# First half's product of gated units and folded weight as seven block products in two groups

## What was changed

For half 0 the product with the folded weight is made in four more steps of the same kind as a gate step: the units are cut into blocks (with sums S1 to S4 made by GpSimd, split by ScalarE and VectorE) and the folded weight, kept unsplit as `wy` with block sums made by GpSimd, is split into the weight slots as gate weights are. The inner dimension is taken in two groups: units 0 and 1 after the fifth gate step, units 2 and 3 after the eighth (GATE_SEQ); the second group is added to the first in `x_raw`. Sums and splits of the tokens of half 1, made beside the product before, are made within the two steps of the second group. Half 1 keeps the plain product, from four blocks of `wy` that are split one in each pair of its gate steps. The diff, cut to its core:

```diff
@@ -66,11 +66,24 @@
...
     GATE_UNITS = B * FG
+    Y_BLOCKS = 4
+    GATE_SEQ = ((False, 0), (False, 1), (False, 2), (False, 3), (False, 4), (True, 0), (True, 1),
+                (False, 5), (False, 6), (False, 7), (True, 2), (True, 3)) \
+        + tuple((False, g) for g in range(GATE_STEPS, GATE_ALL))
+    STEPS_ALL = len(GATE_SEQ)
@@ -148,8 +166,10 @@
...
-        wp_hi = place("wp_hi", [P, FK, D], F32R)
-        wp_lo = place("wp_lo", [P, FK, D], F32R)
+        wy_hi_at, wy_lo_at = [cursor[0] + Y_T * Y_BLOCKS * BLK * 4], [cursor[0]]
+        wy = place("wy", [P, 8, Y_BLOCKS, BLK], F32)
+        wy_hi = place("wy_hi", [P, 4, Y_BLOCKS, BLK], F32R, wy_hi_at)
+        wy_lo = place("wy_lo", [P, 8, Y_BLOCKS, BLK], F32R, wy_lo_at)
...
+        def unit_parts(i):
+            return ((A11, a11, 0), (S3, xh_raw[:, 2, i % 2, :], 2), (S1, xh_raw[:, 0, i % 2, :], 1),
+                    (S2, xh_raw[:, 1, i % 2, :], 3), (A22, c22, 0), (A12, c12, 0), (S4, xh_raw[:, 3, i % 2, :], 4))
@@ -700,6 +733,8 @@
...
+                    if first and s:
+                        sum_wy(3)
...
                         pool.wait_ge(v_split, m + 2)
+                    if first and not s:
+                        sum_wy(2)
...
+            def sum_wy(q):
+                pool.wait_ge(wp_done, 6 if q < K2 else FK)
+                b11, b21, b22, b12 = (wy[:, n, q, :] for n in (Y_B11, Y_B21, Y_B22, Y_B12))
+                t3, t1_, t2, t4 = (wy[:, Y_T + n, q, :] for n in range(4))
+                held()
+                nc.gpsimd.tensor_tensor(t1_, b12, b11, ALU.subtract).then_inc(wy_made, 1)
+                nc.gpsimd.tensor_tensor(t3, b22, b12, ALU.subtract).then_inc(wy_made, 1)
+                pool.wait_ge(wy_made, 4 * q + 1)
+                held()
+                nc.gpsimd.tensor_tensor(t2, b22, t1_, ALU.subtract).then_inc(wy_made, 1)
+                pool.wait_ge(wy_made, 4 * q + 3)
+                held()
+                nc.gpsimd.tensor_tensor(t4, b21, t2, ALU.subtract).then_inc(wy_made, 1)
+                pool.wait_ge(wy_made, 4 * q + 4)
@@ -733,6 +786,9 @@
...
+            sum_wy(0)
+            sum_wy(1)
             attention(0, True, False)
             with pool.Fori(1, DK) as i:
                 attention(i, False, False, making=True)
@@ -761,21 +817,97 @@
...
+            def unit_sums(i):
+                s1, s2, s3, s4 = (xh_raw[:, n, i % 2, :] for n in range(4))
+                pool.wait_ge(ab22_done, i + 1)
+                pool.wait_ge(ab_done, 3 * i + 1)
+                held()
+                nc.gpsimd.tensor_tensor(s1, c21[:, :], c22[:, :], ALU.add).then_inc(hs_sum, 1)
+                pool.wait_ge(ab_done, 3 * i + 2)
+                held()
+                nc.gpsimd.tensor_tensor(s3, a11[:, :], c21[:, :], ALU.subtract).then_inc(hs_sum, 1)
+                pool.wait_ge(hs_sum, 4 * i + 1)
+                held()
+                nc.gpsimd.tensor_tensor(s2, s1, a11[:, :], ALU.subtract).then_inc(hs_sum, 1)
+                pool.wait_ge(hs_sum, 4 * i + 3)
+                pool.wait_ge(ab_done, 3 * i + 3)
+                held()
+                nc.gpsimd.tensor_tensor(s4, c12[:, :], s2, ALU.subtract).then_inc(hs_sum, 1)
...
+            def next_x_sums(n):
+                x = x_raw[:, 1, :, :]
+                low, high = slice(0, K2), slice(K2, DK)
+                if n == 0:
+                    pool.wait_ge(prod, N_PROD * (STEPS_0 - 2))
+                    nc.gpsimd.tensor_tensor(s_raw[:, 2, :, :], x[:, low, t0], x[:, low, t1], ALU.subtract).then_inc(xg_sum, 1)
+                elif n == 1:
+                    nc.gpsimd.tensor_tensor(s_raw[:, 0, :, :], x[:, low, t1], x[:, high, t1], ALU.add).then_inc(xg_sum, 1)
+                elif n == 2:
+                    pool.wait_ge(xg_sum, 2)
+                    held()
+                    nc.gpsimd.tensor_tensor(s_raw[:, 1, :, :], s_raw[:, 0, :, :], x[:, low, t0], ALU.subtract)\
+                        .then_inc(xg_sum, 1)
+                else:
+                    pool.wait_ge(xg_sum, 3)
+                    held()
+                    nc.gpsimd.tensor_tensor(s_raw[:, 3, :, :], x[:, high, t0], s_raw[:, 1, :, :], ALU.subtract)\
+                        .then_inc(xg_sum, 1)
+            def first_gates():
+                for step, (is_y, n) in enumerate(GATE_SEQ[:STEPS_0]):
+                    if is_y and n < K2:
+                        sum_kept(step, step % 2)
+                        last_quarter(step, y_place(n, True, t1))
+                    elif is_y:
+                        if n == K2:
+                            next_x_sums(0)
+                            next_x_sums(1)
+                        sum_kept(step, step % 2)
+                        if n == K2:
+                            next_x_sums(2)
+                        add_y(step, n)
+                        if n == K2:
+                            next_x_sums(3)
+                    elif n % 2 == 0:
+                        unit_first(step, n // 2, 0)
+                    else:
+                        unit_second(step, n // 2, 0)
+                        unit_sums(n // 2)
@@ -831,9 +963,14 @@
...
-            def wp_high(it):
+            def wp_copy(it):
                 act.wait_ge(wp_mm, it + 1)
-                nc.scalar.copy(wp_hi_f[:, bass.ds(it * D, D)], wp_bank(it)).then_inc(wp_hi_done, 1)
+                left = Y_B11 if it < FG else Y_B21
+                group, kt = (it % FG) // K2, it % K2
+                step = (Y_B12 if it < FG else Y_B22) - left
+                blocks = wy[:, left:left + step + 1:step, K2 * group:K2 * group + K2, kt * P:(kt + 1) * P]
+                nc.scalar.copy(blocks, wp_bank(it).rearrange("p (c j n) -> p c j n", c=2, n=P)).then_inc(wp_done, 1)
...
             def gate_high(g, lo, hi):
 
-                if g < GATE_ALL:
-                    act.wait_ge(w_loaded[g % RAWS], 64 * (g // RAWS) + 64)
-                    nc.scalar.copy(w_hi[g % SLOTS][:, lo:hi, :], w_raw[g % RAWS][:, lo:hi, :]).then_inc(w_hi_done, 1)
+                if g >= STEPS_ALL:
+                    return
+                is_y, n = GATE_SEQ[g]
+                if is_y:
+                    act.wait_ge(wy_made, 4 * n + 4)
+                    src = wy[:, lo:hi, n, :]
+                else:
+                    act.wait_ge(w_loaded[n % RAWS], 64 * (n // RAWS) + 64)
+                    src = w_raw[n % RAWS][:, lo:hi, :]
+                nc.scalar.copy(w_hi[g % SLOTS][:, lo:hi, :], src).then_inc(w_hi_done, 1)
@@ -977,11 +1121,71 @@
...
+            def unit_high(i):
+                for part, src, summed in unit_parts(i):
+                    if summed:
+                        act.wait_ge(hs_sum, 4 * i + summed)
+                    elif part == A22:
+                        act.wait_ge(ab22_done, i + 1)
+                    else:
+                        act.wait_ge(ab_done, 3 * i + (2 if part == A11 else 3))
+                    nc.scalar.copy(xh_hi[:, part, i % 2, :], src if summed else src[:, :]).then_inc(hs_hi_done, 1)
+            def next_x_high(lo, hi):
+                x = x_raw[:, 1, :, :]
+                low, high = slice(0, K2), slice(K2, DK)
+                for part, need, src in ((A11, 0, x[:, low, t0]), (S3, 1, s_raw[:, 2, :, :]), (S1, 2, s_raw[:, 0, :, :]),
+                                        (S2, 3, s_raw[:, 1, :, :]), (A22, 0, x[:, high, t1]), (A12, 0, x[:, high, t0]),
+                                        (S4, 4, s_raw[:, 3, :, :]))[lo:hi]:
+                    if need:
+                        act.wait_ge(xg_sum, need)
+                    else:
+                        act.wait_ge(prod, N_PROD * (STEPS_0 - 2))
+                    nc.scalar.copy(xc_hi[:, part, :, :], src).then_inc(xg_hi_done, 1)
+            def first_gates():
+                for step, (is_y, n) in enumerate(GATE_SEQ[:STEPS_0]):
+                    before_y, before = GATE_SEQ[step - 1] if step else (False, 1)
+                    if step:
+                        act.wait_ge(v_done, step - 1)
+                        keep(step, step % 2)
+                    if not before_y and before % 2 == 0:
+                        copy_a11(step - 1, before // 2)
+                    if not is_y and n % 2 == 0 and n:
+                        unit_high(n // 2 - 1)
+                    if is_y and n >= K2:
+                        next_x_high(*((0, 2), (3, 7))[n - K2])
+                    next_gate_first(step)
+                    next_gate_rest(step)
+                    if is_y and n < K2:
+                        act.wait_ge(prod, N_PROD * step + 6)
+                        nc.scalar.copy(y_place(n, False, t0), ps[4 * (step % 2) + BANK_A][:, 0:HALF]).then_inc(y_part_copied, 1)
+                    elif is_y and n == K2:
+                        next_x_high(2, 3)
+                    elif not is_y and n == GATE_STEPS - 1:
+                        unit_high(FG - 1)
+            def split_wy_high(n):
+                if n == 0:
+                    act.wait_ge(w_lo_done, 2 * (STEPS_0 - 1))
```

(183 more changed lines are left out.)

208 lines of the change are left out of this document (103 added, 105 removed).

## What the kernel has to compute

```python
# bucketed attention: B=2, H=8, S=768, head dim 64
q_bits, k_bits = (q @ proj > 0), (k @ proj > 0)          # 6 bits each; attend only where all bits agree
attn = softmax(where(q_bucket == k_bucket, q @ k.T / 8, -1e9))
x = (attn @ v).transpose(0, 2, 1, 3).reshape(1536, 512)
# gated layer, no nonlinearity: w1, w2 [512, 1024], w3 [1024, 1024], w_out [1024, 512]
h = (x @ w1) * (x @ w2) @ w3
x = h @ w_out
# four dense experts with mixing weights p
out = sum(p[:, e] * (relu(x @ w1e[e]) @ w2e[e]) for e in range(4))   # w1e [512, 1024], w2e [1024, 512], float32
```

## Baseline

| what | value |
|---|---|
| time, median of 3 runs | 976.87 us |
| the profiled execution's own time | 976.4 us |
| its span in the profile | 974.4 us |
| TensorE busy / weight loads busy | 966.0 us (99%) / 901.5 us (93%) |
| VectorE / ScalarE / GpSimd busy | 589.6 / 457.7 / 392.0 us |
| granted TensorE clock | 1.00 |
| gates and product of half 0 | from about 290 to 381 us |
| gates and product of half 1 | from 381 to about 474 us |

### Profiler output for the unedited kernel

One profiled execution on the slowest core, in us unless ns is written; L12 is line 12 of the kernel. 1 busy time (PEld: TensorE's weight loads), 2 busy tenths in 40 slices (PEclk: granted clock), 3 DMA queues, 4 the chain that ended last, 5 costly groups with the idle time before them and its releaser, 6 DMA issues.

```text
span 974.4 us, 15671 instructions
## 1 busy us (share of the span) xinstructions
PE 966.0 (99%) x5332; PEld 901.5 (93%) x5332; DVE 589.6 (61%) x930; ACT 457.7 (47%) x844; POOL 392.0 (40%) x410
## 2 busy tenths in 40 slices
PE   9999999999999999999999999999999999999998
PEld 6889999989999999999998989989889899898997
DVE  5779898888877780769654453544535436354442
ACT  4368888878875552555440431503314134042230
POOL 1324777787845310335271340613405125043130
PEclk9999999999999999999999999999999999999999
DMA  8544777654335420301110201102011020100102
GB/s 224 124 106 118 184 184 189 186 142 96 87 110 177 134 76 1 114 1 45 44 44 1 65 23 43 45 1 66 22 43 34 9 65 22 43 23 22 44 24 107
DMA packets 92067, 75.22 MB, mean 77 GB/s; under 512 B 33520, under 2 KB 77808, under 8 KB 92016
## 3 DMA queue, kind: packets, MB, share of 16 engines
q1 hardware_dynamic: 92016, 74.55, 27.9%
HBM read 54.56 MB, written 7.39 MB: 64 GB/s over the span
## 4 chain that ended last, share of the span: by engine, by line
PE 90%; POOL 5%; issue 1%; SPq 1%; DVE 1%; DMA 1%; ACT 0%; POOLq 0%
PE ps L345 25%; PE ps L347 25%; PE ps L346 24%; PE ps L1623 4%; PE ps L1609 3%; PE ps L1612 3%; PE ps L1638 2%; PE ps L1640 2%; PE ps L1588 1%; DMA w_more<-in_moe_w 1%; PE ps L1572 1%; POOL q_cross L604 1%; POOL x_raw L624 1%; POOL q_main L601 1%; DVE expo L1161 1%
## 5 line engine op out<-in xcount | busy, mean ns | idle before, releaser
L758 POOL TENSOR_TENSOR v_sum<-kept,kept 128x384 f32<-128x384 f32 x48 | 49.4, 1030 | 347.2 <-ACT kept L920 347.0
L920 ACT COPY kept<-ps 128x384 f32<-128x384 f32 x144 | 68.5, 479 | 209.0 <-PE ps L347 208.2
L1475 DVE SCALAR_TENSOR_TENSOR acc<-ps,gate,acc 128x512 f32<-128x512 f32 (+1 forms) x97 | 72.2, 744 | 140.2 <-PE ps L347 140.2
L346 PE MATMUL ps<-v_lo,hid_hi 128*128 128x512 f32 (+1 forms) x388 | 150.2, 387 | 0.0
L345 PE MATMUL ps<-v_hi,hid_hi 128*128 128x512 f32 (+1 forms) x388 | 150.2, 387 | 0.0
L347 PE MATMUL ps<-v_hi,hid_lo 128*128 128x512 f32 (+1 forms) x388 | 150.1, 387 | 0.0
L1161 DVE TENSOR_SCALAR_CACHE_REDUCE expo<-ps 128x768 f32<-128x768 f32 x96 | 91.8, 956 | 26.1 <-PE ps L1612 25.8
L1323 DVE TENSOR_TENSOR u_sum<-ps,kept 128x384 f32<-128x384 f32 x48 | 26.8, 557 | 121.7 <-PE ps L347 121.7
L1175 DVE TENSOR_TENSOR pT_lo<-ps,pT_hi 128x768 fp32r<-128x768 f32 x96 | 91.6, 954 | 6.7 <-ACT pT_hi L865 6.0
L851 ACT ACTIVATE expo<-expo,neg_max 128x768 f32<-128x768 f32 x96 | 90.2, 940 | 4.2 <-DVE expo L1161 4.2
L865 ACT CAST pT_hi<-ps 128x768 fp32r<-128x768 f32 x96 | 76.5, 797 | 23.9 <-PE ps L1623 23.5
(11 more groups left out here) (171 smaller groups left out, 2380.6 us busy)
## 6 DMA issues: line engine op xcount, KB each, us to landing
w_raw<-gate_sums SPq DMA_DIRECT2D x16, 512.0 KB, 3.8
e_raw<-in_moe_w SPq DMA_DIRECT2D x64, 128.0 KB, 2.5
v_raw<-in_moe_w SPq DMA_DIRECT2D x32, 256.0 KB, 3.3
w_raw<-in_moe_w SPq DMA_DIRECT2D x48, 128.0 KB, 3.7
made_raw<-in_moe_w SPq DMA_DIRECT2D x16, 256.0 KB, 4.3
gate_sums<-made SPq DMA_DIRECT2D x8, 512.0 KB, 3.5
raw_qk<-in_q SPq DMA_DIRECT2D x16, 192.0 KB, 3.3
raw_qk<-in_k SPq DMA_DIRECT2D x16, 192.0 KB, 4.0
```

The costliest lines, as they stand in the source:

```text
L346: nc.tensor.matmul(out_ps, lhs_hi, rhs_lo, start=False, stop=False, skip_group_check=onto)
L758: nc.gpsimd.tensor_tensor(v_sum[:, :], kept[s][1][:, :], kept[s][2][:, :], ALU.add).then_inc(v_done, 1)
L920: nc.scalar.copy(kept[s][n][:, :], ps[4 * s + n][:, 0:HALF]).then_inc(kept_done, 1)
L1475: nc.vector.scalar_tensor_tensor(acc[:, t, cols], down_bank(h, t, n)[:, cols], gate_f[:, bass.ds(t * E + e, 1)], acc[:, t, cols], ALU.mult ...
```

## On the chip

The edit cost 1.8% of the run time.

The changed kernel takes 993.71 us (median of 4 runs, 992.48 to 997.33) against 976.96 us (median of 4 runs of the kernel before); ratio 1.018, 95% interval 1.0157 to 1.0203. It is slower by 16.7 us. The forecast was 979.4 us, between 976.2 and 982.4, which is slower by 2.5 us.

A forecast was written before the change was run, and what follows sets the result against it. TensorE was taken to bound the kernel where the change acts, so only matmul count and new gaps count: 976.87 - 3.6 + 2.6 + 1.6 + 1.9 = 979.4 us, between 976.2 and 982.4.

The forecast's parts named there:

- the product saves 3.6 us of matmuls: Half 0's product with the folded weight: 192 matmuls (33.3 us) replaced by 168 (29.7 us), 3.6 us less.
- The forecast gap ahead of half 1's product: Before the second half's product, TensorE waits for the folded weight's fourth split piece, begun after the last gate step: 2.6 us.
- the term of 1.6 us for the chain of the last unit: Second group's start: last unit's sums, copies and subtractions, partly covered by 2.1 us of earlier unit's products; estimated gap 1.6 us.
- The term of 1.9 us for VectorE's queue: Second group's two steps (14.8 us): VectorE has about 22 us of work, so the next step's sixth product waits about 1.9 us.
- the forecast took 1.4 us from the kernel before: After the last gate step, VectorE was taken to be busy with the last gated unit until 1.4 us after that step.

## Review

### Why the prediction was wrong

The main cause: in the two steps of the second group (the block products of half 0's last two units with the folded weight) TensorE waits for VectorE, which makes the low parts of the last unit too late. These steps took 27.07 us where their matmuls need 14.84, 12.2 us over. About half of that is contention: VectorE's operations with both inputs in SBUF last up to four times as long because GpSimd works beside them. With GpSimd's four sums of the next tokens (those of half 1) left out, and every VectorE operation kept, the steps took 21.10 us, 6.0 us less, and the kernel 987.4 us in place of 993.7. With TensorE kept busy by filler matmuls, so that its clock stayed whole in these steps, the same omission still shortened them by 4.95 us, and the kernel by 7.1. The other half, 6.3 us with the sums left out, is the length of the chain behind the last gate step, with some 1.5 us of half clock behind its waits.

What was right. The forecast that the product saves 3.6 us of matmuls (33.3 us of 192 for 29.7 of 168) holds: with three causes of waiting taken out (the sums of the next tokens left out, those of the units moved to VectorE, the fourth piece of the folded weight split earlier), 9.1 us of waits and half clock remained and the kernel was 5.6 us slower than before. The forecast gap ahead of half 1's product, 2.6 us for the fourth split piece of the folded weight, was there (2.8 us). With that piece alone split earlier the kernel took 990.55 us, 3.2 us less; the forecast had no term for the 1.65 us that the product then lost at half clock.

The step that failed: the term of 1.6 us for the chain of the last unit, that is, its sums on GpSimd, the copies on ScalarE and the subtractions on VectorE behind the last gate step. Its place was right, its size was not: it measured 10.3 us. The term of 1.9 us for VectorE's queue was short as well: it measured 4.65 us, 1.9 us at the weight split of half 1's first step and 2.75 us at the next tokens' last parts in that half's gates. With these sizes the differences add up, to within 0.1 us, to the 16.3 us between the two profiles: 10.3 and 4.65 us for the two terms, 2.8 and 1.65 us at half 1's product and 1.9 us at the first group, less 3.6 us of matmuls and 1.5 us for an earlier start of the gates.

Two things made the terms too small. The durations were read where GpSimd hardly disturbed VectorE. Six subtractions of 128 x 384, some 0.55 us each alone, took 9.63 us from first start to last end beside GpSimd, and 3.95 us without its sums of the next tokens. In the kernel before, GpSimd stood still while VectorE split the tokens beside half 0's product (0.00 us busy from 350 to 375 us):

```profile
357.56 2.69 DVE L1391 TENSOR_TENSOR xc_lo<-s_raw,xc_hi 128x768 fp32r<-128x768 f32 x3
```

The same kernel held the warning one half later, where VectorE made low parts of the same form while GpSimd worked on the experts' weights from 448.17 us on:

```profile
448.20 4.35 DVE L1391 TENSOR_TENSOR xc_lo<-s_raw,xc_hi 128x768 fp32r<-128x768 f32 x3
```

And VectorE was late already when the chain began: the last gated product ended 3.2 us after the gate step, where the forecast took 1.4 us from the kernel before. The waits for the first two low parts, 2.4 and 1.6 us, are the same with and without the sums of the next tokens, and are alone more than the 1.6 us forecast.

The Trainium skill, "SBUF — State Buffer", section "Who interferes with whom", states the mechanism: a VectorE instruction with two SBUF inputs contends with a GpSimd instruction that reads SBUF; and its section "Summary: rules for kernel authors" says that the one to issue second is blocked until the first ends. The trace agrees: an addition of two SBUF tiles, started 0.02 us after GpSimd's sum, took 2.24 us and ended 0.42 us after it, and the one before, with one input in PSUM, 0.54 us beside GpSimd.

Not all of it is contention. With the sums of the units moved from GpSimd to VectorE as well, the next tokens' sums left out and the piece split early, the second group still took 4.9 us over its matmuls, 3.2 us of waiting and 1.6 us at half clock (981.5 us in all): VectorE makes the seven low parts only behind the unit's last block, and only 2.1 us of matmuls of the earlier unit lie ahead of them. And 1.9 us in and ahead of the first group, where the units' sums run on GpSimd beside VectorE's splits, had no term in the forecast.

The fallen clock is not the main cause. The changed kernel ran at 0.50 from 370 to 380 us, but with TensorE kept busy there and the clock at 1.00 the same two steps took 27.21 us, and the kernel 992.3 us. Half clock cost time where TensorE was the limit: 1.65 us in half 1's product, and 1.6 us in the second group of the run with three causes taken out.

What is left open: all seven profiles with the unsplit folded weight reach the long run of gate matmuls 0.3 to 1.5 us earlier than the one profile before. Whether the fold's shorter chain or the run explains that was not tried.

### What to carry to other kernels

Before work is put beside a full TensorE, add up the queue of the engine that feeds it, with durations taken while the other engines run as they will. For VectorE and GpSimd that means reading which operations have both inputs in SBUF, and not letting GpSimd work through the stretch in which TensorE waits for VectorE's next result. Saving an eighth of a product's matmuls pays only if the operands of the last block are made well ahead of it.

### What the runs showed of the hardware that was not expected

- The same subtraction of 128 x 384 in SBUF took 0.54 to 2.18 us, by what GpSimd did; sums of the same size with an input in PSUM stayed at 0.55 us. GpSimd is slowed too: the units' sums took 1.0 to 2.0 us each.
- Moving 3.8 us of sums from GpSimd to VectorE, the engine that TensorE waits for, did not lengthen the kernel (992.4 us for 993.7, within the spread of the runs).
- TensorE's granted clock fell to 0.50 behind waits of 2.24 and 1.45 us, and that cost nothing while VectorE set the pace (27.21 us at the whole clock, 27.07 us with 10 us at half). Where TensorE set the pace, 11 matmuls at half clock cost 1.65 us.
